# A new period for the attention work woven into a Strassen matmul, with the next tile's operands made at the tile's end

### What does this kernel compute?

```python
kv = einsum('bhsd,bhse->bhde', k, v)            # B 8, H 8, S 576, HD 64
o = einsum('bhsd,bhde->bhse', q, kv)
o = o / sqrt(mean(o*o, -1) + 1e-6) * g_norm     # x: (8, 576, 512), heads joined
u = x + ((x.T @ U) @ V).T                       # rank 32 along the sequence
x2 = u + relu(u @ w_ch1) @ w_ch2                # 512 -> 2048 -> 512
# second block, outside the change:
h = gelu(x2 @ w_in); a, v = split(h); v = layer_norm(v) * g_ln
out = x2 + (a * (w_sg @ v + b_sg)) @ w_out
```

### Which lines change?

The period goes from 14 steps, the length of a group, to 12, so that the four pairs take steps 0 to 47 of a tile and the last eight steps have none. Within the period: attention at 0 for every pair (before, at 11 of the period ahead), the q transposes and k_v at 2 (1), the low-rank product at 8 (4), the transposes of u at 11 (8). The sums and parts of x for the next tile are made mostly in steps 49 to 55 of the tile ahead, by LAST_UT = 47, where some stood in steps 0 to 8 of their own tile. One of the four-way additions of h_st (c22) goes from idx 5 to idx 4, so the counter that frees bank 0 for the next group is 6 where it was 5. The work itself is the same.

```diff
-PERIOD, QK, LOW, UT, ATT = 2 * NI, 1, 4, 8, 11
+PERIOD, QK, LOW, UT = 12, 2, 8, 11
+LAST_UT = (HP - 1) * PERIOD + UT
+HALF_UT = PERIOD + UT
...
 def hook(k):
-    return divmod(k, PERIOD)
+    r, at_ = divmod(k, PERIOD)
+    return (r, at_) if r < HP else (HP, -1)
...  ScalarE
-            X_HIGH_AT = (23, 33, 53, 54)
-            X_HIGH_THEN = (5, 6, 7)
+            X_HIGH_AT = (HALF_UT + 2, HALF_UT + 4, LAST_UT + 4, LAST_UT + 5, LAST_UT + 8)
...
+                    if k < 2 and not first:
+                        x_high(t, par, 5 + k)
...
-                    if first and k == 0:
+                    if at_ == 0:
                         attn_copy(m, BX, BY)
                         squares(m, sq)
-                    if at_ == QK:
+                    elif at_ == QK:
                         std(m)
                         if more:
                             q_copy(m + 1, BX)
                     elif at_ == QK + 1:
                         y_high(m)
-                    elif at_ == LOW + 1:
+                    elif at_ == QK + 2 and more:
+                        act.wait_ge(s_kv, m + 2)
+                        q_copy_tail(m + 1, BY)
+                        kv_copy(m + 1, BY, P)
+                    elif at_ == LOW:
                         a_part(m, BX)
...
-                    elif at_ == ATT and more:
-                        attn_copy(m + 1, BX, BY)
-                        squares(m + 1, sq)
-                    if k in X_HIGH_THEN and not first:
-                        x_high(t, par, 4 + X_HIGH_THEN.index(k))
...  VectorE, in added()
                     nc.vector.tensor_tensor(c12, c12, c22, ALU.add).then_inc(s_ad, 1)
+                    dve.wait_ge(s_ad, NADD * n + 3)
+                    nc.vector.tensor_tensor(c22, c21, c22, ALU.add).then_inc(s_ad, 1)
                 elif idx == 5:
                     dve.wait_ge(s_ad, NADD * n + 4)
                     nc.vector.tensor_tensor(c12, p, c12, ALU.add).then_inc(s_ad, 1)
-                    nc.vector.tensor_tensor(c22, c21, c22, ALU.add).then_inc(s_ad, 1)
...
-            def x_then(t, par, k, first=False):
-                if k == 0 and not first:
-                    x_sum(t, par, 6)
-                elif k in (1, 3) and not first:
-                    x_low(t, par, 2 + k // 2)
-                elif k == 4 and not first:
-                    x_sum(t, par, 4)
-                elif k in (5, 7, 8):
-                    x_low(t, par, 4 + (5, 7, 8).index(k))
+            X_LOW_AT = (0, 1, 4)
...
+                    if k in X_LOW_AT:
+                        x_low(t, par, 4 + X_LOW_AT.index(k))
                     if first and g + 1 < NG and idx in (3, 6) and s_ == 0:
                         w1_low(2 * g + (2, 3)[idx == 6])
...
-                    if at_ == 0:
+                    if at_ == 2:
                         sums(m, sq)
-                    elif at_ == 1:
+                    elif at_ == 3:
                         normalise(m)
-                    elif at_ == 3:
+                    elif at_ == 4:
                         y_low(m)
-                    elif at_ == LOW + 2:
+                    elif at_ == LOW:
                         a_split(m, BX)
-                    x_then(t, par, k, first)
-                    if k == 32:
+                    if k == HALF_UT + 1:
                         x_sum(t + 1, 1 - par, 1)
-                    if k in (33, 54):
-                        x_low(t + 1, 1 - par, (33, 54).index(k))
-                    if k == 52:
+                    if k == HALF_UT + 9:
+                        x_low(t + 1, 1 - par, 0)
+                    if k == LAST_UT + 2:
                         x_sum(t + 1, 1 - par, 2)
+                    if k == LAST_UT + 3:
+                        x_sum(t + 1, 1 - par, 6)
+                    if k == LAST_UT + 4:
+                        x_low(t + 1, 1 - par, 1)
+                    if k == LAST_UT + 6:
+                        x_sum(t + 1, 1 - par, 4)
+                        x_low(t + 1, 1 - par, 2)
+                x_low(t + 1, 1 - par, 3)
...  TensorE
-                if first and k == 0:
+                if at_ == 0:
                     pe.wait_ge(s_uev, m)
                     attention(m, BX, BY)
-                if at_ == QK and more:
+                elif at_ == QK and more:
...
-                elif at_ == ATT and more:
-                    pe.wait_ge(s_uev, m + 1)
-                    attention(m + 1, BX, BY)
...
-                    pe.wait_ge(s_ad, NADD * (n - 1) + (5, 7, 3)[idx])
+                    pe.wait_ge(s_ad, NADD * (n - 1) + (6, 7, 3)[idx])
```

More of the change, by code:

```diff
@@ L844, in last_up_tile @@
                         copied(t, k)
-                    if k in X_HIGH_THEN:
-                        x_high(t, 1, 4 + X_HIGH_THEN.index(k))
+                    if k < 2:
+                        x_high(t, 1, 5 + k)
                     if k == 16:
@@ L1194, in last_up_tile @@
                         added(t, k)
-                    x_then(t, 1, k)
+                    if k in X_LOW_AT:
+                        x_low(t, 1, 4 + X_LOW_AT.index(k))
                     if k in (14, 15, 16, 18):
@@ L1440, in _, with attention_step @@
             u_transposed(3, 4, y_first[0])
-            def attention_step(k, t, first, end):
+            def attention_step(k, t, end):
                 r, at_ = hook(k)
@@ L1499, in up_tile @@
                     if not final:
-                        attention_step(k, t, first, end)
+                        attention_step(k, t, end)
             up_tile(0, 0, first=True)
```

### What did one profiled run look like?

How to read it: one execution, slowest core, us unless ns; L and a number is a source line. 1 busy time by engine, 2 the same in 40 slices (tenths; PEclk the granted TensorE clock), 3 DMA queues, 4 the chain that set the end, 5 groups by cost and what they waited for, 6 DMA issues and landing times.

```text
span 1358.3 us, 22186 instructions
## 1 busy us (share of the span) xinstructions
PE 1305.8 (96%) x8590; PEld 1256.6 (93%) x8590; DVE 868.7 (64%) x1228; ACT 543.2 (40%) x892; POOL 94.5 (7%) x107
## 2 busy tenths in 40 slices
PE   5689999999999998999999999999999999999998
PEld 5689999999999998999999999998898998998997
DVE  5766676657575768898988888885542633525322
ACT  4544443444443433444545454544222323223221
POOL 6120000000000000000000000001110210210100
PEclk9799999999999998999999999999999999999999
DMA  9424454445454437735618265450012021120211
GB/s 231 123 87 156 132 185 146 144 140 162 134 178 153 144 120 243 278 122 167 223 56 278 81 228 171 139 192 23 24 55 90 8 69 46 42 77 23 66 39 40
DMA packets 182023, 170.27 MB, mean 125 GB/s; under 512 B 94112, under 2 KB 152496, under 8 KB 181952
## 3 DMA queue, kind: packets, MB, share of 16 engines
q1 hardware_dynamic: 178992, 164.42, 38.3%
q0 software_dynamic: 1600, 4.56, 1.2%
q10 hardware_dynamic: 1360, 0.30, 0.1%
HBM read 101.08 MB, written 66.06 MB: 123 GB/s over the span
## 4 chain that ended last, share of the span: by engine, by line
PE 88%; DVE 6%; ACT 2%; DMA 2%; issue 1%; SPq 1%; POOL 0%; DVEq 0%; ACTq 0%; POOLq 0%
PE ps L1365 26%; PE ps L1367 25%; PE ps L1366 25%; PE ps L1370 4%; PE ps L1386 2%; PE ps L1394 2%; PE ps L1402 1%; DVE w L1009 1%; DMA hT_scratch<-h_st 1%; PE ps L1413 1%; PE ps L1616 1%; PE ps L1617 1%; DMA wc_raw<-in_moe_w_out 0%; DMA v_raw<-in_v 0%; PE ps L1396 0%
## 5 line engine op out<-in xcount | busy, mean ns | idle before, releaser
L1365 PE MATMUL ps<-x_hi,w 128*128 128x288 f32 x896 | 274.8, 307 | 10.9 <-DVE h_st L1048 4.9
L1366 PE MATMUL ps<-x_lo,w 128*128 128x288 f32 x896 | 268.0, 299 | 0.0
L1367 PE MATMUL ps<-x_hi,w 128*128 128x288 f32 x896 | 267.5, 299 | 0.0
L1365 PE MATMUL ps<-r_hi,w_hi 128*128 128x384 f32 x672 | 225.0, 335 | 2.9 <-DVE r_lo L1187 1.8
L1367 PE MATMUL ps<-r_hi,w_lo 128*128 128x384 f32 x672 | 224.5, 334 | 0.0
L1366 PE MATMUL ps<-r_lo,w_hi 128*128 128x384 f32 x672 | 224.5, 334 | 0.0
L828 ACT ACTIVATE r_hi<-hb 128x768 fp32r<-128x768 f32 x168 | 142.2, 848 | 169.2 <-PE ps L1367 164.3
L1365 PEld LDWEIGHTS ps<-x_hi,w 128*128 128x128 f32 x896 | 172.4, 192 | 14.9 <-DVE h_st L1048 5.3
L1366 PEld LDWEIGHTS ps<-x_lo,w 128*128 128x128 f32 x896 | 172.6, 193 | 0.0
L1367 PEld LDWEIGHTS ps<-x_hi,w 128*128 128x128 f32 x896 | 172.2, 192 | 0.0
L1328 DVE SCALAR_TENSOR_TENSOR vs<-ps,glcol,bias_bc 128x576 f32<-128x576 f32 x32 | 26.1, 814 | 199.8 <-PE ps L1617 199.5
(11 more groups left out here) (166 smaller groups left out, 2507.1 us busy)
## 6 DMA issues: line engine op xcount, KB each, us to landing
hT_scratch<-h_st SPq DMA_DIRECT2D x64, 576.0 KB, 4.3
hb<-hT_scratch SPq DMA_DIRECT2D x24, 1536.0 KB, 7.2
uT_scratch<-x_raw SPq DMA_DIRECT2D x32, 288.0 KB, 2.3
x_st<-uT_scratch SPq DMA_DIRECT2D x24, 384.0 KB, 3.6
x2T_scratch<-x_st SPq DMA_DIRECT2D x24, 384.0 KB, 6.8
x_raw<-x2T_scratch SPq DMA_DIRECT2D x8, 1152.0 KB, 5.9
k_raw<-in_k SPq DMA_DIRECT2D x64, 128.0 KB, 2.9
v_raw<-in_v SPq DMA_DIRECT2D x32, 256.0 KB, 3.0
```

The source lines that it names most:

```text
L1365: mm(dst, ws[0], xs[0], start=first, stop=False)
L1366: mm(dst, ws[0], xs[1], start=False, stop=False)
L1367: return mm(dst, ws[1], xs[0], start=False, stop=last)
```

### How long did it take before?

| | before |
|---|---|
| median of 3 runs | 1360.05 us |
| the profiled execution, its own time | 1360.13 us |
| its span | 1358.3 us |
| PE busy | 1305.8 us (96%) |
| VectorE (DVE) busy | 868.7 us (64%) |
| ScalarE (ACT) busy | 543.2 us (40%) |
| mean granted TensorE clock | 0.987 |
| mean DMA | 125 GB/s |

### What was expected?

The prediction took TensorE as the bound in the up stage, 74.82 of 75 us busy. Its terms, -6 idle, -4 clock, +4 tile ends, -2 rare waits, gave -8, so 1352 us, range 1344 to 1361.

### What happened to the run time?

The edit cost 0.62% of the run time.

The changed kernel is slower, by 0.6%. Its median is 1367.69 us (1366.49 to 1370.57), beside 1359.94 us of the kernel before; the ratio is 1.0062 with a 95% interval of 1.0045 to 1.0080, which is 8.4 us. The profiled span went from 1358.3 to 1367.0 us, the mean clock from 0.987 up to 0.992.

A forecast was written before the change was run, and what follows sets the result against it.

The forecast's parts named there:

- Gain in the first tile: First up tile: shorter TensorE waits save 6 us of idle time and 4 us of the clock's loss.
- the one in the second stayed, as forecast: First tile, second group: w1 subtraction still just ahead of the a_aug operations, so 1.5 to 2 us of wait stays.
- the 4 forecast: First up tile: half of the clock's loss of about 8 us comes back, 4 us.
- the term that was too large: First up tile: of 10.8 us TensorE idle about 4.5 left, so 6 us saved.
- Loss at the tile's end: Tile end: eight VectorE operations, 5.4 us, against six steps, 4.6 to 4.8 us; about 0.6 us at seven boundaries, 4 us.
- The step that failed: Steady tiles: the other rare waits, up to 1.8 us in a window, give about 2 us back.
- the way to slower: 21 periods may wait for ScalarE's evacuation, tile end may cost 2 us; first tile unchanged, about 1372 us; slower 0.13.
- The credit: Steady tiles: about 2 us back from the other rare waits, entered as -2 in the sum.

### Why was the prediction wrong?

The main cause of the slower time: the new period puts three recurring waits into every tile behind the first, 3.16 us a tile where the old order had 0.62 us, and with them the six steady tiles took 14.8 us more. The first tile gained 6.1 us. The kernel went from 1359.9 to 1367.7 us; forecast was 1352.

- **Gain in the first tile, forecast 10 us, was 6.1 us.** The prediction read rightly that TensorE waited there for a_aug because VectorE had the long w1 subtraction ahead in its list. With only that order changed in the old kernel, the time fell from 1359.6 to 1352.2 us. In the changed kernel the wait in the first and the third group went and the one in the second stayed, as forecast: the a_aug waits fell from 7.7 to 2.2 us, where the forecast had 1.5 to 2 us left. What it did not have is that new waits came in. The w1 waits grew from 2.2 to 3.1 us, and the additions of products 2, 3 and 5 took 3.4 us that they had not taken. All idle time of TensorE from 50 to 130 us fell from 12.4 to 10.0 us, 2.4 us where 6 were forecast. The clock rose from 0.89 to 0.96; over 80 us that would be 5.6 us, but part of the low clock lay in idle time, and what is left of the 6.1 us beside the idle time is 3.7 us (an estimate by difference), near the 4 forecast. So the term that was too large is the idle time.
- **Loss at the tile's end, forecast 0.6 us a boundary, was 0.85 to 1.28 us by the matmul rows.** Mechanism and place were right: a queue of VectorE operations in front of the addition that frees bank 0. With one low part of x moved out of that queue the wait fell from 0.85 to 0.18 us, one spacing of 0.67 us, at six of seven boundaries. Only the size was off; over seven boundaries it is 4 us forecast and 6.7 measured.
- **The step that failed: the other waits of the steady tiles were to give 2 us back.** The forecast went through the tile's end and the first tile, and took the middle of the tile as free of new waits, with the old rare ones gone. It is not. In the third group the normalisation of the fourth pair now falls between the additions of products 5 and 6. VectorE idles 0.81 us for ScalarE, then makes the low part of y, and only then the addition that TensorE waits for: 1.26 us a tile, 7.9 us over the six tiles, where the forecast had 2 us gained. With the low part of y placed behind the addition, the kernel took 1360.3 us, 6.8 us less. This is the largest single part of the loss.
- **The wait that stood only as the way to slower.** Attention one step behind the u transposes was named there for ScalarE's evacuation, but not priced in the sum. It is 0.27 us in each of 18 places behind the first tile, 4.9 us. With two steps between them the kernel took 1363.5 us, 4.3 us less. One step of matmuls takes 0.80 us and the evacuation alone 0.74 us; with the two handings over it took more than the step. That is a near tie, and a near tie that recurs 18 times belongs into the sum.
- **The credit.** Before, a steady tile had 0.62 us of small waits, and two longer ones of 1.8 and 1.5 us stood in single tiles. These did mostly go. But all idle rows of the weight loads from 130 to 515 us come to 7.2 us before and 20.9 us after, so that what came is nearly three times what went.

What is shown and what is not: that each of the three waits costs what the trace says is shown by an edit of its own, in the tile's length. Transposes of u a step earlier took off 0.87 us (0.81 in the rows), the low part of y behind the addition 1.26 us (1.26), and the low part of x behind its addition 0.68 us (0.68 of 1.09; no run removed the rest). The part of the change that takes one addition of h_st (c22) from product 5 to product 4 is neither gain nor loss: undoing it alone moved 0.67 us of wait from the tile's start to the fourth group and left 1368.4 us. With it undone and the two working edits in place, the kernel took 1355.6 us and a steady tile 62.5 us, so that the three edits account for nearly all of the tile's growth. What the late first additions of the first tile cost (a wait of 2.0 us) was not tried by itself; with the same lists for that tile it was 0.2 us in another profile, so it is no fixed cost.

### What carries over to other kernels?

In a stage whose main engine is 99% busy, a new interleave of the side work must be walked through for every release that the main engine waits for, in every phase of the pattern and not only where the change is largest: side work with a period of 12 steps meets groups of 14 in a different way in each period, and here a single bad meeting, in one period of four, was the largest part of the loss. An operation that waits for another engine should not stand in front of one that is ready and that the main engine needs; swapping two such entries was worth 6.8 us of 1360 here. Look for the one bad ordering before changing the pattern: in the old kernel a swap of two entries in the first tile gave 6.7 us of the whole time, and as much in that tile as the new pattern did (79.2 and 79.8 us for it, 86.6 before).

### What did the runs show of the hardware?

VectorE's small operations for a_aug can take several times their usual length while GpSimd works. In the old kernel with the w1 subtraction moved, VectorE's rows and GpSimd's rows at the same time:

```profile
79.71 0.28 DVE L984 TENSOR_TENSOR part<-ps,part 128x128 f32<-128x128 f32 x1
80.02 0.89 DVE L986 CAST a_aug<-part 128x128 fp32r<-128x128 f32 x1
80.95 1.38 DVE L989 TENSOR_TENSOR a_aug<-part,a_aug 32x128 fp32r<-32x128 f32 x1
```
```profile
79.54 1.29 POOL L278 TENSOR_TENSOR w_raw<-w_raw 128x512 f32<-128x512 f32 x1
80.91 1.27 POOL L280 TENSOR_TENSOR w_raw<-w_raw 128x512 f32<-128x512 f32 x1
```

Where GpSimd is idle the cast takes 0.23 us in this tile and the subtraction 0.28 us. Here the cast ends at 80.91 us, when GpSimd starts its last sum at 80.91, and the subtraction at 82.33 us, just behind the end of that sum at 82.18; the operation with one input in PSUM (L984) took its usual 0.28 us. The w1 subtraction shows it too: in the second group of the old kernel it took 3.00 us beside GpSimd's sums, and 2.02 us where GpSimd was idle. So part of the a_aug waits in the second group probably comes from this and not from the order of VectorE's list; how much was not tested. The Trainium skill, SBUF — State Buffer, section "Who interferes with whom", says that a VectorE instruction with two SBUF inputs contends with a GpSimd instruction that reads SBUF, that an instruction in a two-port mode, which a copy or cast can enter, contends with GpSimd too, and that in that mode the one that issues second is blocked for the whole instruction of the other. The rows of the subtractions agree, and so does the cast's; in which mode the cast ran no row shows, and no run here took GpSimd's sums away.

The clock stood at its 2.4 GHz level throughout the steady tiles (1.00 in every 5 us from 130 to 510 us) in seven of the eight kernels traced, although TensorE idled two to six times a tile, for up to 1.7 us. The exception is the changed kernel with the addition into c22 put back at product 5, behind a wait of 2.06 us:

```profile
499.71 0.40 PE L1365 MATMUL ps<-x_hi,w 128*128 128x288 f32 x1 [2.06 <-DVE h_st L1060]
```
```profile
500.00:505.00 5.00, 5.00 (x29) 5.00 (x28) 0.80 (x3) 0.93 (x2) 0.00 (x0) 0.66 0.62 236
```

In the kernel before it was 0.50, 1.2 GHz, from 65 to 70 us, after TensorE had idled 2.83 us. In the changed kernel the same five microseconds had 1.00, although TensorE had idled 2.02 us up to 60.20 us; it was 0.66 there from 110 to 115 us, after 2.52 us of idle time. So a wait of 2 us was followed by a lower clock in one place and not in another.
